# Half of an on-chip weight product from rounded parts, in a fused attention and MLP kernel

**Profile.** One profiled execution on the slowest core, in us unless ns is written; L12 is line 12 of the kernel. 1 busy time (PEld: TensorE's weight loads), 2 busy tenths in 40 slices (PEclk: granted clock), 3 DMA queues, 4 the chain that ended last, 5 costly groups with the idle time before them and its releaser, 6 DMA issues.

```text
span 997.4 us, 17194 instructions
## 1 busy us (share of the span) xinstructions
PE 982.9 (99%) x6442; PEld 916.0 (92%) x6442; DVE 484.7 (49%) x1212; ACT 418.5 (42%) x1017; POOL 238.9 (24%) x326
## 2 busy tenths in 40 slices
PE   6999999999999999999999999999999999999998
PEld 3766899999999999999999999999999999999997
DVE  6788886776767776635667542212212212212211
ACT  4677776566665656433345533112112112112111
POOL 7566544554444454254000000000000000000000
PEclk9999999999999999999999999999999999999999
DMA  8443321121221210021013201001001001001001
GB/s 331 144 132 119 128 65 53 38 65 64 65 65 65 64 41 27 1 85 43 1 47 123 85 1 33 1 1 32 0 0 32 0 0 32 0 0 32 0 0 32
DMA packets 23962, 51.05 MB, mean 51 GB/s; under 512 B 2140, under 2 KB 11484, under 8 KB 23896
## 3 DMA queue, kind: packets, MB, share of 16 engines
q1 hardware_dynamic: 23688, 49.56, 15.1%
q10 hardware_dynamic: 208, 0.63, 0.2%
HBM read 45.30 MB, written 4.87 MB: 50 GB/s over the span
## 4 chain that ended last, share of the span: by engine, by line
PE 96%; DVE 2%; DMA 1%; ACT 1%; issue 0%; DVEq 0%; ACTq 0%
PE ps L619 30%; PE ps L552 19%; PE ps L629 15%; PE ps L567 10%; PE ps L531 5%; PE ps L475 4%; PE ps L489 4%; PE ps L515 4%; PE ps L467 2%; PE ps L505 2%; DMA kb<-cum_parts 0%; DVE xs L933 0%; DMA cum<-f 0%; DVE wtile L968 0%; PE ps L585 0%
## 5 line engine op out<-in xcount | busy, mean ns | idle before, releaser
L619 PE MATMUL ps<-xc,wtile 128*128 128x384 f32 x1728 | 311.1, 336 | 0.0
L619 PEld LDWEIGHTS ps<-xc,wtile 128*128 128x128 f32 x1728 | 301.6, 188 | 5.1
L552 PE MATMUL ps<-xs,wtile 128*128 128x256 f32 x1728 | 226.8, 283 | 0.2 <-DVE xs L933 0.2
L552 PEld LDWEIGHTS ps<-xs,wtile 128*128 128x128 f32 x1728 | 213.1, 189 | 2.0 <-DVE xs L933 0.6
L1055 DVE TENSOR_TENSOR prod_c<-ps,prod_c 128x384 f32<-128x384 f32 x72 | 40.2, 558 | 293.3 <-PE ps L619 293.3
L629 PE MATMUL ps<-wod,uc 128*128 128x512 f32 x648 | 160.7, 393 | 0.0
L629 PEld LDWEIGHTS ps<-wod,uc 128*128 128x128 f32 x648 | 120.5, 188 | 23.6 <-DVE uc L1058 1.3
L395 POOL TENSOR_SCALAR probs<-probs,row_inv 128x128 f32<-128x128 f32 (+2 forms) x144 | 80.8, 572 | 195.3 <-DVE row_inv L887 195.3
L567 PE MATMUL ps<-us,w 128*128 128x256 f32 x864 | 115.6, 283 | 0.9 <-DVE us L987 0.9
L670 ACT ACTIVATE probs<-probs,row_min 128x128 f32<-128x128 f32 (+2 forms) x144 | 84.0, 584 | 66.5 <-DVE row_min L877 65.4
L821 ACT ACTIVATE prod_c<-ps 128x384 f32<-128x384 f32 x72 | 35.4, 492 | 180.4 <-PE ps L619 180.4
(11 more groups left out here) (80 smaller groups left out, 1020.5 us busy)
## 6 DMA issues: line engine op xcount, KB each, us to landing
qk_raw<-qk SPq DMA_DIRECT2D x31, 608.0 KB, 3.8
w_raw<-w_gv SPq DMA_DIRECT2D x12, 512.0 KB, 3.4
v_raw<-v_l SPq DMA_DIRECT2D x16, 320.0 KB, 4.3
out<-act_T SPq DMA_DIRECT2D x18, 256.0 KB, 2.7
w_raw<-w SPq DMA_DIRECT2D x8, 512.0 KB, 4.7
w3T<-w3t SPq DMA_DIRECT2D x7, 512.0 KB, 6.3
wo_raw<-wo SPq DMA_DIRECT2D x12, 256.0 KB, 2.5
wout<-w_out SPq DMA_DIRECT2D x4, 512.0 KB, 6.6
```

Source lines behind the costliest of these rows:

```text
L552: mm = pe.matmul(ps[:, up_bank(n), j * CB:(j + 1) * CB], up_w(t, a, j, kt), xs[:, c % 2, b, kt, :], start=(kt == 0 and x == 0), stop=(kt = ...
L619: mm = pe.matmul(ps[:, slot + j, 0:CC], up_w(t, a, j, kt), xc[:, b, kt, :], start=(kt == 0 and x == 0), stop=(kt == KT - 1 and x == 2))
```

**Timings so far.**

| what | before |
|---|---|
| median of 3 runs | 999.67 us (999.3 to 999.76) |
| profiled execution | 999.32 us, span 997.4 us |
| TensorE busy (PE) | 982.9 us, 99% of the span |
| VectorE (DVE), ScalarE (ACT), GpSimd (POOL) busy | 484.7, 418.5, 238.9 us |
| weight product's multiplications (line 531) | 61.6 us, from 7.6 to 109.9 us, two records to a product |
| GpSimd's copy of K into `kb` (line 366) | 32 times, mean 728 ns |
| granted TensorE clock | 1.00 |

**Task.**

```python
# attention: 4 x 8 heads, S = 576, D = 64
scores = q @ k.T / sqrt(D) + cum[:, None] - cum[None, :]     # causal
x = softmax(scores) @ v                                      # 2304 tokens x 512
# first MLP, d_ff 1024
h = (x @ w1) * (x @ w2) @ w3
x = h @ w_out
# second MLP, d_ff 1536
xn = x / sqrt(mean(x * x) + 1e-6) * rms_g
out = (silu(xn @ w_gate) * (xn @ w_val)) @ w_out2
```

**Patch.** Row blocks 0 to 3 of the weight product stay as they are. Blocks 4 to 7 are computed from high and low fp32r parts of `w3` and `w_out`, in three passes. ScalarE makes the high parts; VectorE makes the low parts of `w_out` (groups 2 to 8) and GpSimd those of `w3` (groups 9 to 18). GpSimd also takes the low parts of the up weights over from VectorE, at other groups. In exchange the second copy of K's high part, into `kb`, becomes a DMA from `ka` for all heads but the first two. The up weights use other tiles (`TILE`). At the start a third piece stands before the first scores, the first 128 rows of `w_out` have a load of their own, and `f` is loaded from ScalarE's queue.

```diff
     def w34_pieces(s):
         if s < 0:
-            return range(2)
-        return range(2 + s * 30 // B_SLOT, 2 + (s + 1) * 30 // B_SLOT) if s < B_SLOT else range(0)
+            return range(3)
+        return range(3 + s * 29 // B_SLOT, 3 + (s + 1) * 29 // B_SLOT) if s < B_SLOT else range(0)
-    W12_SLOT = (*range(11, 21), *range(24, 30))
+    W12_SLOT = (14, 14, 19, 20, 21, 23, 24, 25, 26, 27, 27, 28, 28, 29, 30, 31)
+    SPLIT = 4
+    WOUT_SLOT = (2, 2, 3, 4, 5, 6, 7, 8)
+    W3_SLOT = (9, 10, 12, 13, 15, 16, 17, 18)
+    TILE = (2, 3, 6, 7, 4, 5, 0, 1, *range(FT, FT2))
...
+            def copy_k(h):
+                sp.wait_ge(k_hi, h + 1)
+                sp.dma_start(kb[0:64, h % 2, :].bitcast(F32), ka[0:64, h % 2, :].bitcast(F32)).then_inc(kb_in[h % 2], 16)
...
-            sp.dma_start(cum[:, 0, :], f).then_inc(f_in, 16)
             first = w3T[0][:, :, :].rearrange("p f n -> p (f n)")
             sp.dma_start(first[:, 0:2 * P], w3t[0, :, 0:2 * P]).then_inc(w3_first, 16)
-            load_wout(0)
+            sp.dma_start(wout[:, 0, :], w_out[0:P, :]).then_inc(wout_first, 16)
+            sp.dma_start(wout[:, 1, :], w_out[P:2 * P, :]).then_inc(wout_in[0], 16)
             sp.dma_start(first[:, 2 * P:FT * P], w3t[0, :, 2 * P:FT * P]).then_inc(w3_in[0], 16)
             load_wout(1)
+            load_wout(2)
             load_qk(1)
             load_v(0)
-            load_wout(2)
...
                 pool.tensor_copy(ka[:, side, :], raw).then_inc(k_hi, 1)
-                pool.wait_ge(k_hi, 2 * h + 1)
-                pool.tensor_copy(kb[0:64, side, :], raw[0:64, :]).then_inc(k_hi, 1)
-                pool.wait_ge(k_hi, 2 * h + 2)
+                pool.wait_ge(k_hi, h + 1)
+                if h < 2:
+                    pool.tensor_copy(kb[0:64, side, :], raw[0:64, :]).then_inc(k_twice, 1)
+                    pool.wait_ge(k_twice, h + 1)
...
+            def w12_lo_part(i):
+                t, half = i // 2, slice(i % 2 * KT * P, (i % 2 + 1) * KT * P)
+                pool.wait_ge(w12_hi, i + 1)
+                pool.tensor_tensor(wtile[:, TILE[t], LO, half], w_raw[t][:, half], wtile[:, TILE[t], HI, half].bitcast(F32),
+                                   ALU.subtract).then_inc(w12_lo, 1)
+            def w3_lo_part(i):
+                n, half = SPLIT + i // 2, slice(i % 2 * 4, i % 2 * 4 + 4)
+                pool.wait_ge(w3s_hi, i + 1)
+                hi, lo = w3_parts(n)
+                pool.tensor_tensor(lo[:, half, :], w3T[n][:, half, :], hi[:, half, :].bitcast(F32),
+                                   ALU.subtract).then_inc(w3s_lo, 1)
...
+                for i in of_slot(W3_SLOT, s):
+                    w3_lo_part(i)
+                for i in of_slot(W12_SLOT, s):
+                    w12_lo_part(i)
...
             def w34_piece(w):
                 n, quarter = divmod(w, 4)
+                if n < SPLIT:
...
+                        mm = pe.matmul(ps[:, Y + n % 2, :], w3T[n][:, fb, :], wout[:, fb, :],
+                                       start=(fb == 0), stop=(fb == FT - 1))
+                else:
+                    if quarter % 2 == 0:
+                        pe.wait_ge(w3s_lo, 2 * (n - SPLIT) + quarter // 2 + 1)
+                    if n == SPLIT:
+                        pe.wait_ge(wout_lo, 2 * quarter + 2)
+                    for fb in fbs:
+                        for x, (a, b) in enumerate(PASSES):
+                            mm = pe.matmul(ps[:, Y + n % 2, :], w3_parts(n)[a][:, fb, :], wout_parts[b][:, fb, :],
+                                           start=(fb == 0 and x == 0), stop=(fb == FT - 1 and x == 2))
...
+            act.dma_start(cum[:, 0, :], f).then_inc(f_in, 16)
             act.dma_start(qk_raw[:, 0, :], qk[0]).then_inc(qk_in[0], 16)
...
+                for i in of_slot(WOUT_SLOT, s):
+                    wout_hi_part(i)
+                for i in of_slot(W3_SLOT, s):
+                    w3_hi_part(i)
+                for i in of_slot(W12_SLOT, s):
+                    w12_hi_part(i)
...
+            def wout_lo_part(i):
+                if i == 0:
+                    dve.wait_ge(cum_saved, 16)
+                    for h in range(2):
+                        dve.wait_ge(cum_in[h], 32)
+                dve.wait_ge(wout_hi, i + 1)
+                dve.tensor_tensor(wout_parts[LO][:, i, :], wout[:, i, :], wout_parts[HI][:, i, :].bitcast(F32),
+                                  ALU.subtract).then_inc(wout_lo, 1)
...
-                if s in W12_SLOT:
-                    w12_lo_part(W12_SLOT.index(s))
+                for i in of_slot(WOUT_SLOT, s):
+                    wout_lo_part(i)
```

More of the change, by code:

```diff
@@ L70, in b_pieces, with of_slot @@
         return range((s - B_SLOT) * 12 // 5, (s - B_SLOT + 1) * 12 // 5) if B_SLOT <= s < SLOTS else range(0)
-    W12_SLOT = (*range(11, 21), *range(24, 30))
+    W12_SLOT = (14, 14, 19, 20, 21, 23, 24, 25, 26, 27, 27, 28, 28, 29, 30, 31)
[3 more added lines that the diff above has]
+    TILE = (2, 3, 6, 7, 4, 5, 0, 1, *range(FT, FT2))
+    def of_slot(slots, s):
+        return [i for i, x in enumerate(slots) if x == s]
     TAIL_PIECES = range((SLOTS - B_SLOT) * 12 // 5, 3 * STEPS)
@@ L133, in fused_kernel @@
         LATE = place[0]
-        xs, _ = at("xs", [P, 2, 2, KT, CB], F32R)
-        us, _ = at("us", [P, 2, 2, CB], F32R)
+        xs, XS_PLACE = at("xs", [P, 2, 2, KT, CB], F32R)
+        us, US_AT = at("us", [P, 2, 2, CB], F32R)
         prod, _ = at("prod", [P, 2, CB], F32)
@@ L155, in fused_kernel @@
         HALF_B = TILE_B // 2
-        w_raw = [at(f"w_raw{t}", [P, 2 * KT * P], F32, W_AT + t * TILE_B + HALF_B)[0] for t in range(FT2)]
+        w_raw = [at(f"w_raw{t}", [P, 2 * KT * P], F32, W_AT + TILE[t] * TILE_B + HALF_B)[0] for t in range(FT2)]
         w3T = [at(f"w3T{i}", [P, FT, P], F32, W_AT + 2 * TILE_B + i * HALF_B)[0] for i in range(FT)]
         wout, _ = at("wout", [P, FT, DM], F32, W_AT + 6 * TILE_B)
-        w34, _ = at("w34", [P, FT, 2, DM], F32R, W_AT + FT * TILE_B)
+        w34, W34_AT = at("w34", [P, FT, 2, DM], F32R, W_AT + FT * TILE_B)
+        wout_parts = [at("wout_hi", [P, FT, DM], F32R, XS_PLACE)[0], at("wout_lo", [P, FT, DM], F32R, W_AT)[0]]
+        hi_places = (US_AT, W34_AT + 6 * HALF_B, W34_AT + 7 * HALF_B)
+        w3_hi = [at(f"w3_hi{i}", [P, FT, P], F32R, x)[0] for i, x in enumerate(hi_places)]
+        w3_lo = [at(f"w3_lo{i}", [P, FT, P], F32R, W_AT + 2 * TILE_B + (SPLIT + i) * HALF_B)[0] for i in range(FT - SPLIT)]
         place[0] = LATE
@@ L187, in fused_kernel @@
         qa_ready, qb_ready = sem("qa_ready"), sem("qb_ready")
-        k_hi, k_ready = sem("k_hi"), sem("k_ready")
+        k_hi, k_twice, k_ready = sem("k_hi"), sem("k_twice"), sem("k_ready")
+        kb_in = [sem("kb_in_A"), sem("kb_in_B")]
         v_hi, v_ready = sem("v_hi"), sem("v_ready")
@@ L194, in fused_kernel @@
         o_ps, o_copied, x_part, x_ready = sem("o_ps"), sem("o_copied"), sem("x_part"), sem("x_ready")
+        wout_first = sem("wout_first")
         wout_in = [sem(f"wout_in{i}") for i in range(4)]
@@ L198, in fused_kernel @@
         w3_in = [sem(f"w3_in{i}") for i in range(FT)]
+        wout_hi, wout_lo = sem("wout_hi"), sem("wout_lo")
+        w3s_hi, w3s_lo = sem("w3s_hi"), sem("w3s_lo")
+        w34_half = sem("w34_half")
         w34_ps, w34_hi, w34_lo = sem("w34_ps"), sem("w34_hi"), sem("w34_lo")
@@ L220, in up_w, with w3_parts @@
             c0 = (j * KT + kt) * P
-            return wtile[:, t, part, c0:c0 + P]
+            return wtile[:, TILE[t], part, c0:c0 + P]
+        def w3_parts(n):
+            return w3_hi[(n - SPLIT) % 3], w3_lo[n - SPLIT]
         def unit_place(s, i):
@@ L309, in _ @@
                     load_cum(2 * p + 1)
+                    copy_k(2 * p + 1)
                 if grp == 0 and p + 1 < PAIRS:
@@ L316, in _ @@
                     sp.dma_start(g_col[:, :], g).then_inc(g_in, 16)
[L317 to L322, removed]
                 if grp == 2 and p + 1 < PAIRS:
@@ L326, in _ @@
                     load_cum(2 * p + 2)
-                if s in (12, 17, 22):
-                    sp.wait_ge(w34_ps, {12: 4, 17: 6, 22: FT}[s])
-                    for t in {12: (2, 3), 17: (4,), 22: (5, 6, 7)}[s]:
+                    copy_k(2 * p + 2)
+                if s in (11, 12, 18, 22):
+                    sp.wait_ge(w34_ps, {11: SPLIT, 12: SPLIT, 18: 6, 22: FT}[s])
+                    if s == 12:
+                        sp.wait_ge(wout_lo, FT)
+                    for t in {11: (0, 1), 12: (2, 3), 18: (4,), 22: (5, 6, 7)}[s]:
                         load_w12(t)
@@ L456, in scores @@
                     pe.wait_ge(cum_in[0], 16 * (p + 2))
+                    if p >= 1:
+                        pe.wait_ge(kb_in[0], 16 * p)
                 if grp == 2:
@@ L460, in scores @@
                     pe.wait_ge(cum_in[1], 16 * (p + 2))
+                    if p >= 1:
+                        pe.wait_ge(kb_in[1], 16 * p)
                 if s >= 1:
@@ L521, in w34_piece @@
```

(46 more changed lines are left out.)

**Effect.** The kernel needs nearly the same time, 0.5% more.

| | before | after |
|---|---|---|
| median | 999.58 us (6 runs) | 1004.52 us (6 runs, 1002.43 to 1005.89) |
| profiled execution, span | 999.32 us, 997.4 us | 1004.49 us, 1002.6 us |
| mean granted TensorE clock, profiled execution | 1.00 | 0.997 |
| GpSimd busy | 238.9 us | 250.8 us |

The ratio is 1.005, 95% interval 1.004 to 1.006: about 5 us slower, where 5 us faster was forecast.

What follows compares the result with a forecast made beforehand. TensorE was taken to bound the stretch where the change acts: 999.7 - 5.4 (rounded products) - 1.2 (start) + 1.5 (GpSimd) = 994.6 us. The range was 992.0 to 998.8 us.

Steps and rivals of the forecast that it cites:

- The saving on TensorE: Weight product between attention pieces: 32 products go from one fp32 multiplication to three rounded ones, 0.17 us each, 5.4 us saved.
- the 1.5 us put on GpSimd: Groups 9 to 22: GpSimd's 24 added low parts sometimes delay the probabilities TensorE transposes next, a loss of 1.5 us.
- The strongest way to the other side: GpSimd's queue paces groups 9 to 22, half a microsecond more each, 7 us: 1000.1 us; chance of slower 0.09.
- The start: Before the first scores: a third piece moves 1.72 us into TensorE's waits and a smaller load starts it sooner; 1.2 us gained.
- VectorE and ScalarE only exchange work, with room: VectorE and ScalarE swap work and have room for it; no time was put on this in the sum.
- TensorE is busy there, so the gain stays: Later in the kernel: nothing changes and TensorE is busy, so the gain is kept to the end; no separate size.

**Why the prediction was wrong.**

**The saving on TensorE was right.** It was forecast that a rounded product saves 0.17 us over an fp32 one, 5.4 us for 32. A piece of two products went from 1.72 to 1.39 us, so 16 pieces save 16 x 0.33 = 5.3 us of TensorE's work, or nearer 5: the four pieces right ahead of a product with `v` took 1.47 to 1.49 us.

**The term that failed is the 1.5 us put on GpSimd.** The prediction knew that GpSimd takes over 24 subtractions of 1.33 us and that it stands ahead of TensorE's transposes. It judged by a count of busy time (26 of 30 us) in groups 9 to 22 of the attention's 80 (a group is a fifth of a pair of heads, some 4 to 5 us), and took the remainder for room. Measured, GpSimd was busy 27.88 of 30 us between 70 and 100 us, and the added work cost about 8.3 us, in two pieces:

- About 3.8 us in group 31, past the groups that the prediction looked at. There the last low part of the up weights stands in GpSimd's queue behind the normalisation and 2.4 us of work for the next pair's `v`. TensorE waited 2.88 us for it, and the granted clock then fell to half, 1.2 GHz, so that the 24 multiplications behind it took 4.44 us, instead of 2.86 at the full clock. Between groups 32 and 37 the changed kernel loses 4.6 us. With that one part made a group earlier, and nothing else changed, the kernel took 1000.68 us instead of 1004.52.
- About 4.4 us in shorter waits through groups 9 to 30. Before, GpSimd idled between two normalisations; the low parts were put into that idle time, and the next normalisation then came late. The chain of waits from 71 to 90 us runs through GpSimd's queue. The prediction also had no term for what the parts do to VectorE: an addition over two columns of row sums, ahead of the normalisation, lasted 0.72 to 1.28 us instead of 0.16 where it met a low part on GpSimd, seven times, and one of TensorE's longest waits, 1.13 us for VectorE's row minimum, comes at the end of unbroken work of VectorE behind the last of them. With the 24 parts cut from 512 to 64 columns, and the last one in its earlier place, the kernel took 996.26 us instead of 1000.68 with whole parts. That run shortens both, the queue and the hold on VectorE, so how the 4.4 us divide between them stays open.

GpSimd's added subtractions, with these 8.3 us, are the main cause of the outcome: the forecast of 994.6 us with 1.5 us on GpSimd replaced by 8.3 gives 1001.4. Of the 3.1 us left to 1004.52, 1.2 are the start's; the rest matches a part of the saving that did not come back even with the parts cut (1.7 us in groups 7 to 22), whose cause stays open; TensorE's largest wait left there is for VectorE's row minimum, 0.8 us.

The Trainium skill, GPSIMD Engine Reference, 3.1 Elementwise, puts a two-input operation on GpSimd at 1.96 times VectorE's time. The traces agree: the same up-weight part of 128x512 took 1.43 us on GpSimd and 0.69 on VectorE, which is 2.1 times, and a part of `w3` 1.35 and 0.76, 1.8 times.

**The strongest way to the other side was named, and came nearest.** It said that GpSimd's queue sets the pace of groups 9 to 22, which costs 7 us and gives 1000.1 us. It lacked the long wait in group 31, the clock behind it and the hold on VectorE. It deserved more than a chance of 0.09.

**The start gave nothing.** 1.2 us were counted for a third piece ahead of the first scores. TensorE did begin 1.8 us sooner, at 5.76 us. But up to 11 us the records of these pieces start 0.62 to 0.99 us apart, and later 0.43; four such slow ones stand at the start before the change and six after it, which takes back 1.1 us. (The spacing of 0.85 us is that of the records at the lower clock level, 1.2 GHz, in the kernel with the parts cut, though the windows list 1.00 for the start; the trace's first clock entry is at 10.6 us before and 10.8 after.) Then the fourth piece waited 1.34 us for rows of `w_out`, where it had not waited before. At group 2 the changed kernel is still 0.7 us ahead for the work done; at group 7, with 11 pieces done in both kernels, 0.1 us.

**"VectorE and ScalarE only exchange work, with room" did not quite hold.** In the changed kernel TensorE waits 1.3 us for VectorE's row minimum, for which it had not waited before. With the 24 parts moved from GpSimd to VectorE the kernel took 996.67 us, faster than before the change, and VectorE then led the chain of waits, busy 19.24 of 20.38 us in five groups. Neither GpSimd nor VectorE took this work for nothing.

**"TensorE is busy there, so the gain stays" held for what was lost:** the 6.0 us of group 37 are still there at group 77, and 5.2 at the end (spans of 1002.6 and 997.4 us). Between groups 7 and 22 the changed kernel does 14 pieces at 0.33 us less, 4.6 us less work, and takes the same 63.6 us as before. The trace counts 3.0 us of that stretch as idle on TensorE. Most of the other 1.6 is waiting too: idle time is counted from the end of a record, and a record of a rounded piece lasts 0.39 us where the next one usually starts after 0.23. By their usual spacing the records behind its seven waits come 4.1 us late in all. Even with the parts cut, 2.9 of those 4.6 us came back.

**What to carry to other kernels.**

A saving on a full TensorE was worth here only the slack of the next engine in the loop: ask of each engine that receives work what it is due to release next, what stands before that in its in-order queue, and whether the new work lengthens instructions of another engine, not how busy it is on average. A producer's last piece must be checked against its consumer's own step, group by group, up to the last one; a wait of 2.88 us on a full TensorE cost half as much again here through the clock. Moving one entry of the schedule by one group was worth 3.8 us.

**What the runs showed of the hardware.**

After TensorE had idled 2.88 us the granted clock averaged 0.50 from 165.0 to 167.5 us and was back at 1.00 by 170. The Trainium skill, TensorE: Matmul & The Clock Gate, Part 1, has two states in its table, half the clock and all of it; the trace agrees with its 0.50. Falls did not come alike in every execution of a kernel: the kernel with the last part moved took 999.4 to 1000.2 us where its mean clock was 1.00, and 1001.2 to 1002.3 us where it was 0.997 or 0.998. With the parts cut, the profiled execution had its fall at the start, behind a wait of only 1.58 us for `w_out` and shorter ones of 0.2, at 0.60 and 0.72 in two windows:

```profile
15.00:17.50 2.50, 2.06 (x3) 1.03 (x4) 1.80 (x3) 0.59 (x1) 2.50 (x4) 0.60 1.02 411
17.50:20.00 2.50, 2.50 (x7) 1.38 (x7) 0.50 (x3) 0.00 (x0) 1.69 (x4) 0.72 0.87 253
```

Its scores of group 2 began at 21.74 us, against 20.14 in the changed kernel's profile, which kept the full clock there behind a wait of 1.34 us.

A VectorE addition over 128x2 elements that met a GpSimd subtraction of 128x512 ended only 0.02 to 0.03 us after it: seven such took 0.72 to 1.28 us in the changed kernel, against 0.16 in the median. With the subtractions cut to 64 columns the longest took 0.40 us, and with all of them on VectorE 0.28. Four that began inside GpSimd's subtractions for `v` (128x320) took only 0.14 or 0.15 us in the changed kernel, so not every GpSimd subtraction does this; the reason is not shown.
